# Zeroing only the rows of dropped tokens, by a scatter on GpSimd, in a retention and mixture-of-experts kernel

**Profile.** One profiled execution on the slowest core, in us unless ns is written; L12 is line 12 of the kernel. 1 busy time (PEld: TensorE's weight loads), 2 busy tenths in 40 slices (PEclk: granted clock), 3 DMA queues, 4 the chain that ended last, 5 costly groups with the idle time before them and its releaser, 6 DMA issues.

```text
span 370.2 us, 8699 instructions
## 1 busy us (share of the span) xinstructions
PE 336.9 (91%) x2881; PEld 314.7 (85%) x2882; DVE 224.2 (61%) x475; ACT 169.9 (46%) x333; POOL 143.9 (39%) x140
## 2 busy tenths in 40 slices
PE   6999999998657699769999999999999999999992
PEld 3899988897237699769999999999999998999992
DVE  1456788868225166653765666667686766667841
ACT  1443342334014265543555546546655665565641
POOL 2655576664453005140415054152343423710523
PEclk9999999999978699998999999999999999999997
DMA  7967999994549489533435555555555645550101
GB/s 300 352 247 260 370 317 327 344 348 125 204 101 344 177 277 336 181 124 101 168 137 185 169 179 188 170 185 184 168 192 167 218 138 208 177 170 2 65 0 57
DMA packets 23494, 73.71 MB, mean 199 GB/s; under 512 B 5786, under 2 KB 5786, under 8 KB 23456
## 3 DMA queue, kind: packets, MB, share of 16 engines
q1 hardware_dynamic: 15840, 57.40, 44.8%
q0 software_dynamic: 7328, 14.81, 11.5%
q10 hardware_dynamic: 288, 1.05, 0.7%
HBM read 63.79 MB, written 19.19 MB: 224 GB/s over the span
## 4 chain that ended last, share of the span: by engine, by line
PE 82%; issue 5%; DVE 5%; DMA 4%; ACT 2%; POOL 0%; POOLq 0%; ACTq 0%; DVEq 0%
PE bank L559 20%; PE bank L561 18%; PE bank L563 18%; PE bank L438 4%; PE bank L455 4%; PE bank L476 4%; PE bank L489 4%; PE bank L546 3%; PE bank L551 3%; PE bank L466 2%; DMA mask<-in_mask 2%; DVE w_lo L810 2%; DVE probs L790 1%; DMA x_rows<-x_nat,row_of 1%; DMA x_gat<-x_rows,fetch_row 1%
## 5 line engine op out<-in xcount | busy, mean ns | idle before, releaser
L559 PE MATMUL bank<-m_hi,w_hi 128*128 x512 | 157.9, 308 | 15.0 <-issue 10.8
L561 PE MATMUL bank<-m_hi,w_lo 128*128 x512 | 154.7, 302 | 0.0
L563 PE MATMUL bank<-m_lo,w_hi 128*128 x512 | 154.7, 302 | 0.0
L559 PEld LDWEIGHTS bank<-m_hi,w_hi 128*128 128x128 f32 x512 | 98.2, 192 | 20.3 <-issue 20.1
L810 DVE TENSOR_TENSOR w_lo<-w_raw,w_hi 128x512 fp32r<-128x512 f32 x128 | 90.0, 703 | 37.6 <-ACT w_hi L680 36.4
L561 PEld LDWEIGHTS bank<-m_hi,w_lo 128*128 128x128 f32 x512 | 98.2, 192 | 0.0
L563 PEld LDWEIGHTS bank<-m_lo,w_hi 128*128 128x128 f32 x512 | 98.1, 192 | 0.0
L680 ACT ACTIVATE w_hi<-w_raw 128x512 fp32r<-128x512 f32 x128 | 80.1, 626 | 20.6 <-PE bank L563 20.1
L366 POOL DMA_INDIRECT x_gat<-x_rows,fetch_row x24 | 27.2, 1135 | 99.7 <-DVE slot_gate L927 90.4
L965 DVE SCALAR_TENSOR_TENSOR m_lo<-bank,m_hi 128x384 fp32r<-128x384 f32 x64 | 35.7, 558 | 49.4 <-ACT m_hi L734 48.0
L734 ACT ACTIVATE m_hi<-bank 128x384 fp32r<-128x384 f32 x64 | 31.5, 492 | 61.2 <-PE bank L563 61.2
(11 more groups left out here) (78 smaller groups left out, 331.3 us busy)
## 6 DMA issues: line engine op xcount, KB each, us to landing
w_raw<-in_weights SPq DMA_DIRECT2D x64, 512.0 KB, 3.3
qk_raw<-in_qk SPq DMA_DIRECT2D x18, 512.0 KB, 5.5
kv_raw<-in_kv SPq DMA_DIRECT2D x17, 512.0 KB, 6.9
out<-zeros SPq DMA_DIRECT2D x8, 576.0 KB, 6.5
x_gat<-x_rows,fetch_row POOLq DMA_INDIRECT x40, 3.8
out<-y_nat,slot_id POOLq DMA_INDIRECT x40, 2.7
kv_raw<-in_kv ACTq DMA_DIRECT2D x1, 512.0 KB, 5.0
mask<-in_mask ACTq DMA_DIRECT2D x1, 512.0 KB, 7.0
```

What stands on the lines that cost most here:

```text
L559: pe.matmul(dst[:, 0:n], w_hi[slot][:, k, :], m_hi[:, row, cols].rearrange("p a n -> p (a n)"), start=(k == 0), stop=False)
L561: pe.matmul(dst[:, 0:n], w_lo[slot][:, k, :], m_hi[:, row, cols].rearrange("p a n -> p (a n)"), start=False, stop=False)
L563: last = pe.matmul(dst[:, 0:n], w_hi[slot][:, k, :], m_lo[:, row, cols].rearrange("p a n -> p (a n)"), start=False, stop=(k == DC - 1))
```

**Timings so far.**

| what | value |
| --- | --- |
| time, median of 3 runs | 371.69 us (370.25 to 374.38) |
| profiled execution: its time | 372.29 us |
| its span in the profile | 370.2 us |
| TensorE busy | 336.9 us (91%) |
| VectorE busy | 224.2 us (61%) |
| GpSimd busy | 143.9 us (39%) |
| HBM written | 19.19 MB |
| zero fill, 8 transfers of 576 KB, issue to landing | 6.5 us (median) |
| share of the chain of waits: TensorE; "issue" | 82%; 5% |

**Task.**

```python
ret = scale * (q @ k.T) * Dmat            # Dmat: decay gamma ** (i - j) for i >= j, else 0
x = (ret @ v) laid out as 2304 tokens x 512
logits = x @ w_gate                       # 8 experts
expert_idx = argmax(logits); gate_w = softmax(logits)[expert_idx]
for i in range(N):                        # capacity = 576
    e = expert_idx[i]
    if counts[e] < capacity:
        disp[e, counts[e]] = x[i]; pos[i] = counts[e]; counts[e] += 1; keep[i] = True
h = maximum(disp @ w1, 0); y = h @ w2     # 512 -> 1024 -> 512, per expert
out = zeros((N, D))
for i in range(N):
    if keep[i]: out[i] = gate_w[i] * y[expert_idx[i], pos[i]]
```

**Patch.** The eight fill transfers and the wait for them are gone, and with them SyncE's waits for the zeroed buffer and for the first turned rows. The buffer of zeros shrinks from 128x1152 to 128x512. VectorE makes, after the list of the first expert's slots, a list `unserved`: a token's own id where its position in its expert is beyond the capacity, and an id out of bounds (4096 more) where it is kept. GpSimd scatters zero rows by this list, in 18 indirect transfers of 128 rows, between the gathers of the second and the third expert. SyncE waits for them at the end of the program. A table of constants is 8 columns wider.

```diff
-FILLS = 8
-FILL = TOKENS // C * D // FILLS
...
+    t[:, T_LIMIT:T_FIRST] = TOKENS * np.arange(E) + CAP
...
-        zeros = sb("zeros", [C, FILL])
+        zeros = sb("zeros", [C, D])
...
-            sp.wait_ge(filled, 1)
-            sp.wait_ge(xs_tr, NA)
             for i in range(len(w_early), W_ALL):
                 load_weights(i)
-                fill = i - len(w_early)
-                if fill < FILLS:
-                    sp.dma_start(out.rearrange("(p r) d -> p (r d)", p=C)[:, fill * FILL:(fill + 1) * FILL], zeros[:, :]
-                                 ).then_inc(out_zeroed, 16)
...
+            sp.wait_ge(out_zeroed, 16 * NCH)
...
             gather(0)
             gather_second(0)
             gather(1)
+            pool.wait_ge(unserved_made, 1)
+            for c in range(NCH):
+                pool.indirect_dma_start(
+                    out=out[:, :], out_offset=bass.IndirectOffsetOnAxis(ap=unserved[:, c:c + 1], axis=0),
+                    in_=zeros[:, :], in_offset=None,
+                    bounds_check=TOKENS - 1, oob_is_err=False).then_inc(out_zeroed, 16)
             gather(2)
             gather_second(1)
-            pool.wait_ge(out_zeroed, 16 * FILLS)
...
             take_main_slots(0)
+
+            link(dve.tensor_tensor(limit[:, :, :], onehot[:, :, :],
+                                   table[:, T_LIMIT:T_FIRST].unsqueeze(1).broadcast_to((C, NCH, E)), ALU.mult))
+            link(dve.tensor_reduce(limit_of[:, :], limit[:, :, :], AX.X, ALU.add))
+            link(dve.tensor_tensor(within[:, :], limit_of[:, :], l_max[:, :], ALU.is_gt))
+            link(dve.tensor_scalar(kept_off[:, :], within[:, :], float(OUTSIDE), None, ALU.mult))
+            dve.tensor_tensor(unserved[:, :], token_id, kept_off[:, :], ALU.add).then_inc(unserved_made, 1)
```

More of the change, by code:

```diff
@@ L35 @@
 T_RANK = T_SD + PERIOD * PAIRS
-T_FIRST = T_RANK + E
+T_LIMIT = T_RANK + E
+T_FIRST = T_LIMIT + E
 T_SHARE = T_FIRST + E
@@ L67, in shape_constants @@
     t[:, T_SD:T_RANK] = (head_of[:, None, :] ** base[None, :, None]).reshape(C, -1)
-    t[:, T_RANK:T_FIRST] = E - np.arange(E)
+    t[:, T_RANK:T_LIMIT] = E - np.arange(E)
+    t[:, T_LIMIT:T_FIRST] = TOKENS * np.arange(E) + CAP
     t[:, T_FIRST:T_SHARE] = TOKENS * np.arange(E)
@@ L162, in retention_moe @@
         counts = sb("counts", [1, E + 1], i32)
+        limit = sb("limit", [C, NCH, E])
+        limit_of = sb("limit_of", [C, NCH])
+        within = sb("within", [C, NCH])
+        kept_off = sb("kept_off", [C, NCH])
+        unserved = sb("unserved", [C, NCH], i32)
         with ExitStack() as one:
@@ L229, in retention_moe @@
         out_zeroed = sem("out_zeroed")
+        unserved_made = sem("unserved_made")
         w_come = [sem(f"w_come{i}") for i in range(RAWS)]
@@ L833, in pick_expert @@
                 dve.wait_ge(dif_made, r + 1)
-                rank = table[:, T_RANK:T_FIRST].unsqueeze(1).broadcast_to((C, g, E))
+                rank = table[:, T_RANK:T_LIMIT].unsqueeze(1).broadcast_to((C, g, E))
                 link(dve.scalar_tensor_tensor(out=ranked[:, first:last, :], in0=l_dif[:, first:last, :], scalar=0.0,
```

**After the run.** New time over old: 1.0066, so slower.

| what | before | after |
| --- | --- | --- |
| median of 20 runs | 371.07 us | 374.13 us |
| profiled execution: its time | 372.29 us | 378.12 us |
| its span | 370.2 us | 376.3 us |
| GpSimd busy | 143.9 us | 162.5 us |
| moved by DMA | 73.71 MB | 69.03 MB |

The ratio of after to before is 1.0066, with a 95% interval of 1.0041 to 1.0091: about 2.4 us slower.

What follows compares the result with a forecast made beforehand. TensorE was taken to bound the kernel from 110 us on. Fill, list and scatters were put at about nothing and the shorter gap at 1.3 us: 371.7 - 1.3 = 370.4 us, range 366.5 to 373.5.

Steps and rivals of the forecast that it cites:

- no weight arrival is waited for now: Second expert's weight loads: they need no longer wait for the transposes, but this was counted as no gain or loss.
- Removing the fill takes almost nothing off the path: TensorE, mainly 109 to 140 us: it does not feel the fill, so removing 4.7 MB of writes directly saves almost nothing.
- The list fits into VectorE's idle time: VectorE before the first eviction: five small added operations take at most 3.45 us, against 3.76 us of idle time.
- The way to slower that the prediction named: VectorE: five linked operations push the first eviction back by up to 3.45 us, TensorE stops, 375 us; slower overall 0.12.
- The 18 scatters fit into GpSimd's wait: GpSimd before the gather of 142.04 us: 18 empty scatters, about 1.25 us apiece, take 22.5 of 27.36 us waiting.
- The gap of 4.10 us shrinks by a third: TensorE's issue gap at 119.65 us: emptier DMA queues may shorten it; a third, 1.3 us, is counted as gain.
- code arriving late: TensorE's gap at 119.65 us: its code may arrive late behind fill, weights and gathers; 1.3 us of gain counted.
- The lower end of the range: TensorE's gap at 119.65 us: the whole gap goes, with the slow restart, 5 us, giving 366.5 us.

**Why the prediction was wrong.**

**The outcome.** 370.4 us was forecast, with a range up to 373.5; it came to 374.13 us against 371.07, a ratio to the kernel before of 1.0066 (1.0041 to 1.0091). It was slower, where a little faster had been forecast.

**The main cause.** With the fill, SyncE also lost its wait for the first expert's turned rows. The wait had an effect that the prediction doesn't name: it kept two weight loads of 512 KB out of the moment at which the last token rows are scattered to `x_rows`. Without it they are issued with one more load at 94 us, as the last six scatters begin, the DMA engines fill up (a share of 1.03 at 416 GB/s, with the compute engines nearly idle), and the last scatter lands 5.9 to 6.2 us after its issue in four kernels with early loads, against 2.8 to 2.9 us in three with the loads held back (and 4.47 us in the one trace of the kernel before). All gathers, and so the first expert, wait for that landing. The kernel before without fill, list and scatters is at a ratio of 0.9971 (0.9937 to 1.0006) with this wait and of 1.0074 (1.0035 to 1.0112) without it; the changed kernel with the wait put back is at 0.9972 (0.9929 to 1.0014), and with the loads held only until the stores have landed at 0.9984 (0.9942 to 1.0027). That is the cause shown from both sides.

An estimate of the size: two loads of 0.524 MB at the 416 GB/s of that window are 2.5 us of full DMA engines; the landing came 3.0 to 3.3 us later. The rest is not accounted for. On how the two streams meet, the Trainium skill, page "DMA: Bandwidth & Descriptors", section "Queues, rings and completion order", says that each DMA engine takes turns, packet by packet, between the queues that have work for it. By that rule the scatters, on GpSimd's queue, share the engines with the loads on SyncE's and are not served first. The traces agree: the landing stretched from 2.88 to 5.86 us when only the loads were added.

**The step that failed.** The prediction did see that the second expert's loads would no longer wait for the transposes, and passed it over with "no weight arrival is waited for now". So this term of the sum was put at nothing. It measured 3.3 us from the last scatter's issue to the first expert product, and 1.0% in time, some 3.8 us, between the two kernels that differ by the wait alone. That nobody waits for the weights is true, but it is the wrong question: loads that nobody waits for delayed here a transfer that everybody waits for. The chain of the kernel before had that transfer on it, from 96.11 to 100.58 us, at the end of retention; the prediction weighs only what comes after 109 us, where the fill ran.

**"Removing the fill takes almost nothing off the path": right.** Without fill and with the old wait the ratio was 0.9971 (0.9937 to 1.0006), 0.3% or nothing.

**"The list fits into VectorE's idle time": right.** The five operations took 1.28 us, where 3.45 us had been allowed, and 2.57 us of idle time were left before the first eviction. The way to slower that the prediction named, a late first eviction through this list, did not occur: the time came near its 375 us, but for another reason, so that the figure was nearly met is luck.

**"The 18 scatters fit into GpSimd's wait": right, if narrowly.** They took 24.7 us where 22.5 were forecast (1.08 us each on average; the price of 0.95 us was that of a single empty scatter), and left 2.17 us before the next gather. With list and scatters in place of the fill, the old wait kept, the kernel was at 0.9972, the same as with neither.

**"The gap of 4.10 us shrinks by a third": right in size, its cause open.** It was 2.53 us after, 1.57 us shorter where 1.3 had been counted. All six kernels without a fill had 2.2 to 2.7 us, with and without scatters of zero rows, which by itself would fit the prediction. But the kernel before with its whole fill and two early loads had 2.77 us, with the DMA engines as full in the gap (a share of 0.96) as in the gap of 4.10 us (1.00). The gap in the kernel before with two early loads, and in the one without the fill:

```profile
127.29 2.77 issue
...
118.00 2.73 issue
```

So a full set of DMA engines does not by itself make the gap long, and 4.10 us was seen in one trace only. In each trace an instruction transfer of 0.02 MB runs in the gap (in one it begins 0.2 us ahead of it), so code arriving late, as the prediction guessed, is not ruled out; but the profile doesn't say which engine that code is for, and in the kernel before this transfer began only 0.6 us before the gap's end. What fills the gap stays open. (The lower end of the range, 366.5 us, takes 5.2 us off for the gap and the slow restart, where 5 us are named.)

**A second suspect that fell.** While the landing is awaited TensorE idles 3.81 us in the changed kernel (2.08 before), and the granted clock falls to half, 1.2 GHz (0.50 from 106 to 112 us); the six matmuls that keep it busy then take 5.49 us and not 2.84. In the two kernels that differ by the wait alone, first with the wait, then without:

```profile
99.42 2.84 PE L421 MATMUL bank<-zeros 128*128 128x512 f32 x6 [0.54 <-DMA x_rows<-x_nat,row_of]
103.74 5.49 PE L419 MATMUL bank<-zeros 128*128 128x512 f32 x6 [3.53 <-DMA x_rows<-x_nat,row_of]
```

That looks like a further loss of 2.6 us, but little of it reaches the first product: from the landing to it these two kernels took 9.1 us where the matmuls took 2.84 us and 9.5 us where they took 5.49 us, 0.4 us apart.

**What stays open.** The one trace of the kernel before has a landing of 4.47 us with its loads held back, 1.6 us over the three other kernels of that kind. The DMA engines were hardly fuller meanwhile (shares of 0.62 and 0.23 in 96 to 98 and 98 to 100 us, against 0.53 and 0.34 with the fill alone removed); what made it longer isn't known. It isn't known either why the kernel before with two loads let through early took 376.39 us in six scattered runs, some 2 us more than the late landing was expected to cost. Also open is the clock at the start: in 9.4 to 14 us it was 0.63 in three of the eight traces (two with the small zero buffer, one with the big one) and 1.00 in five (one with the small, four with the big). So the size of the buffer does not decide it by itself; whether it moves the odds can't be told from eight traces. The slowdown doesn't need it: without fill and wait, with the big buffer and a clock of 1.00 there, the ratio was 1.0074. Nor does the small buffer show a cost with the old wait kept: 0.9972 with small buffer, list and scatters, 0.9971 with the big buffer and neither.

**What to carry to other kernels.**

A wait does more than guard the data that it names: it also decides which transfers are in flight together. When a change removes one, list every transfer that will now be issued earlier, and look on the chain for the transfer that is landing at that time; "nobody waits for this load" doesn't make it free. Here the remedy is one line: hold the loads until the stores that others wait for have landed. With that the new scheme is as fast as the old one (371.71 us against 372.31, ratio 0.9984, 0.9942 to 1.0027), though not faster by any amount that these runs show.

**What the runs showed of the hardware that was not expected.**

- An indirect transfer whose indices are all out of bounds still costs GpSimd 1.08 us on average, and its queue 80 packets (18 of them added 1,440 packets and 0.01 MB). It costs instructions and packets, no bandwidth.
- The page's line of HBM bytes cannot be used to see a saving through skipped rows. It reads 19.19 MB written both before and after, though the fill of 4.7 MB is gone and no zero row was written; the kernel without fill and scatters reads 14.47 MB. It seems to count indirect transfers at their issued size; the packet line, 73.71 MB before and 69.03 MB after, shows what moved.
